# Layer four of the first token chunk in the four layer banks, later attention tiles, masks in two steps, a changed end of layer three

## What was changed

The first chunk's layer four adds up in `M[0..3]`, not in the two score banks, the transpose bank and the output bank; it waits bank by bank for the last readers of layer three, and takes its tiles in the order 0, 2, 1, 3. Steps may reach eight further into layer four. The later tiles start at other steps, the last one at 99 instead of 93. The masks of the four head pairs come in two steps instead of four, and exponentials, sums, normalising and norm steps move with them. The waits at the top of layer four are gone, and the splits of its weights lie at steps. The eight banks of the wide chunk are numbered anew. At the end of the wide chunk's layer three, the first splits for its last layer come in another order on ScalarE and VectorE, and on TensorE the product M4 comes before the second output block.

```diff
-    STEPS = LAST_AT + 8
+    STEPS = LAST_AT + 16
-    S_AT, M_AT, E_AT = 0, (0, 1, 2, 3), (1, 2, 3, 4)
-    I_AT, N_AT, WINDOW_AT, T_AT = (3, 5), (3, 3, 5, 5), 8, (5, 5, 7, 7)
-    PV_AT, SQ_AT, XG_AT, RED_AT = (10, 0), (10, 0), (11, 4), (11, 1)
-    ONES_AT, EPS_AT, POW_AT, SPREAD_AT, XN_AT = (15, 5), (15, 5), (15, 5), (17, 7), (18, 8)
-    BASES = (4, 17, 31, 44, 56, 69, 81, 93)
+    S_AT, M_AT, E_AT = 0, (0, 0, 1, 1), (1, 1, 2, 2)
+    I_AT, N_AT, WINDOW_AT, T_AT = (2, 4), (2, 3, 4, 4), 8, (5, 5, 7, 7)
+    PV_AT, SQ_AT, XG_AT, RED_AT = (10, 0), (10, 0), (11, 3), (11, 1)
+    ONES_AT, EPS_AT, POW_AT, SPREAD_AT, XN_AT = (13, 5), (13, 5), (13, 5), (15, 7), (16, 8)
+    BASES = (4, 17, 31, 45, 59, 72, 85, 99)
...
-        ACC = [SC[0], SC[1], PT, O]
-        Z = [M[0], M[1], M[2], SC[0], SC[1], PT, M[3], O]
+        ACC = [M[0], M[1], M[2], M[3]]
+        Z = [SC[0], SC[1], PT, M[0], M[1], M[2], O, M[3]]
...
             def stage4():
-                pe.wait_ge(masked, NPAIR * NT)
-                pe.wait_ge(pT_even, 2 * NT)
-                pe.wait_ge(pT_odd, 2 * NT)
-                pe.wait_ge(xn_ready, NT - 1)
...
-                        order = [(t, kb) for kb in range(2) for t in range(TILES)]
+                        order = [(t, kb) for kb in range(2) for t in (0, 2, 1, 3)]
...
+                        if kt == 0 and t < TILES - 1:
+                            pe.wait_ge(relu_ready, (F2 - 1, F2, F2 - 2)[t])
+                        if kt == 0 and t == TILES - 1:
+                            pe.wait_ge(squared, NT - 1)
+                            pe.wait_ge(xg_ready, NT - 1)
...
                 for t in (0, 1):
                     out_wide_tile(0, t)
                 m3(last)
-                for t in (0, 1):
-                    out_wide_tile(1, t)
-                for t in (0, 1):
-                    out_wide_tile(2, t)
                 m4(last)
-                for t in (0, 1):
-                    out_wide_tile(3, t)
+                for kt in range(1, KEPT):
+                    for t in (0, 1):
+                        out_wide_tile(kt, t)
...
                 g21(q - 2)
                 if q + 1 < PAIRS:
                     a_high(q + 1)
+                else:
+                    narrow_high(NARROW1)
+                    g_wide_high(0)
                 relu12(q - 1)
                 copy_u2(q)
                 square12(q - 1)
                 if q + 1 < PAIRS:
                     b_high(q + 1)
+                else:
+                    narrow_high(NARROW1 + 1)
                 g22(q - 1)
                 g11(q)
-                g12(q - 1)
-                if q == PAIRS - 2:
-                    g_wide_high(0)
-                    g_wide_high(1)
-                    narrow_high(NARROW1)
-                if q == PAIRS - 1:
-                    g_wide_high(2)
-                    g_wide_high(3)
-                    narrow_high(NARROW1 + 1)
+                if q + 1 < PAIRS:
+                    g12(q - 1)
             copy_u4(PAIRS - 1)
+            g_wide_high(1)
+            relu12(PAIRS - 1)
+            g12(PAIRS - 2)
+            g_wide_high(2)
+            g_wide_high(3)
             g21(PAIRS - 2)
-            relu12(PAIRS - 1)
             square12(PAIRS - 1)
...
-                if q == PAIRS - 2:
+                if q == PAIRS - 1:
+                    narrow_low(NARROW1)
                     g_wide_low(0)
-                    g_wide_low(1)
-                    narrow_low(NARROW1)
-                if q == PAIRS - 1:
-                    g_wide_low(2)
-                    g_wide_low(3)
                     narrow_low(NARROW1 + 1)
```

More of the change, by code:

```diff
@@ L249, in rms_bank @@
         def rms_bank(tau):
-            return M[tau] if tau < 2 else M[2] if tau == NT - 1 else SC[1]
+            return M[tau] if tau < 2 else SC[1]
         def out_bank(tau):
-            return M[3] if tau == 1 or tau >= TILES else O
+            return M[3] if tau == 1 or TILES <= tau < NT - 1 else O
         def up_bank(p, half):
@@ L565, in mean_squares @@
                 pe.wait_ge(masked, NPAIR * (2 if tau < 2 else 4 if tau < TILES else min(tau + 2, NT)))
-                if tau == NT - 1:
-                    pe.wait_ge(relu_ready, F2 - 2)
                 after(pe, xn_ready, tau if tau > 2 else 0)
@@ L1878, in _ @@
             g_low(F2 - 1)
-            w_low(SLOT4 + AHEAD)
             for s in range(LAST_AT, STEPS):
                 attention_steps(s)
-            w_low(SLOT4 + 1 + AHEAD)
+                if s % 4 == 2:
+                    w_low(slot_at(s) + AHEAD)
             x_sum(0)
@@ L1885, in _ @@
             x_sum(2)
-            w_low(SLOT4 + 2 + AHEAD)
             x_part_low(X11, x_rows[:, 0:KH, 0:HT], 1)
@@ L1889, in _ @@
             x_part_low(X22, x_rows[:, KH:KC, HT:WT], 3)
-            w_low(SLOT4 + 3 + AHEAD)
             x_part_low(X_S1, first[:, :, :], 4)
@@ L2013, in _ @@
             relu_square(PAIRS - 1, 22)
+            g_wide_low(1)
+            g_wide_low(2)
             c21(PAIRS - 1)
             relu_square(PAIRS - 1, 21)
+            g_wide_low(3)
             narrow_low(NARROW1 + 2)
@@ L2159, in _ @@
                     w_high(slot_at(s) + AHEAD)
-            w_high(SLOT4 + AHEAD)
             for s in range(LAST_AT, STEPS):
                 attention_steps(s)
-            for n in range(SLOT4 + 1 + AHEAD, SLOTS):
+                if s % 4 == 0:
+                    w_high(slot_at(s) + AHEAD)
+            for n in range(SLOT4 + 4 + AHEAD, SLOTS):
                 w_high(n)
```

## The computation

```python
def _attn_ref(q, k, v):
    k_sum = k.reshape(B, H, nb, 32, D).max(axis=3)
    v_sum = v.reshape(B, H, nb, 32, D).mean(axis=3)
    scores_l = where(|i - j| < 16, scale * q @ k.T, -1e9)
    scores_s = scale * q @ k_sum.T + log(32)
    a = softmax(concatenate([scores_l, scores_s]))
    return a @ concatenate([v, v_sum])

def _moe_ref(x, w_gate, w_val, w_out, rms_g):       # d_model 512, d_ff 1536
    xn = x / sqrt(mean(x * x) + 1e-6) * rms_g
    return silu(xn @ w_gate) * (xn @ w_val) @ w_out

def _moe2_ref(x, w_in, w_out, s, b):                # d_ff 2048
    r = maximum(x @ w_in, 0)
    return (s * r * r + b) @ w_out
```

## Baseline

| | before |
| --- | --- |
| time, median of 3 runs | 627.71 us (627.7 to 627.89) |
| profiled execution: its time | 627.74 us |
| profiled execution: its span | 625.9 us |
| TensorE (PE) busy | 610.6 us, 98% of the span |
| VectorE (DVE) busy | 407.6 us, 65% |
| ScalarE (ACT) busy | 299.2 us, 48% |
| GpSimd (POOL) busy | 107.2 us, 17% |
| mean granted TensorE clock | 0.997 |
| PE in the chain that ended last | 81%, with 11% "issue" and 4% POOL |

### Profiler output for the unedited kernel

How to read it: one execution, slowest core, us unless ns; L and a number is a source line. 1 busy time by engine, 2 the same in 40 slices (tenths; PEclk the granted TensorE clock), 3 DMA queues, 4 the chain that set the end, 5 groups by cost and what they waited for, 6 DMA issues and landing times.

```text
span 625.9 us, 9127 instructions
## 1 busy us (share of the span) xinstructions
PE 610.6 (98%) x3225; PEld 501.5 (80%) x3225; DVE 407.6 (65%) x758; ACT 299.2 (48%) x618; POOL 107.2 (17%) x180
## 2 busy tenths in 40 slices
PE   9999999999997899999999999999999999899997
PEld 5798888878786777888888888888888887788886
DVE  8998767654387667857887878843488785543311
ACT  5865444533455544045454456613158878542211
POOL 6734325246316142000000000000000000000000
PEclk9999999999999989999999999999999999999999
DMA  9961731224332213122212123110202033300003
GB/s 313 294 198 35 244 90 52 88 89 136 107 105 68 68 34 102 63 106 68 64 38 68 53 82 102 34 35 3 99 2 67 35 102 101 96 7 1 0 1 134
DMA packets 25292, 52.88 MB, mean 84 GB/s; under 512 B 7584, under 2 KB 11808, under 8 KB 25248
## 3 DMA queue, kind: packets, MB, share of 16 engines
q1 hardware_dynamic: 24096, 50.21, 25.2%
q10 hardware_dynamic: 1152, 2.10, 0.9%
HBM read 49.16 MB, written 3.15 MB: 84 GB/s over the span
## 4 chain that ended last, share of the span: by engine, by line
PE 81%; issue 11%; POOL 4%; ACT 2%; DVE 1%; DMA 1%; POOLq 0%; ACTq 0%; DVEq 0%
PE mlp L584 11%; PE mlp L585 11%; PE mlp L586 11%; PE scores L584 4%; PE scores L585 4%; PE scores L586 4%; PE mlp L822 2%; PE mlp L821 2%; POOL probs L2054 2%; PE mlp L820 2%; POOL w_hi L2078 2%; PE attn_out L584 1%; PE attn_out L586 1%; PE attn_out L585 1%; PE turns L537 1%
## 5 line engine op out<-in xcount | busy, mean ns | idle before, releaser
L584 PE MATMUL mlp<-x_hi,w_hi 128*128 128x512 f32 (+1 forms) x192 | 71.2, 371 | 0.0
L585 PE MATMUL mlp<-x_lo,w_hi 128*128 128x512 f32 (+1 forms) x192 | 68.7, 358 | 0.0
L586 PE MATMUL mlp<-x_hi,w_lo 128*128 128x512 f32 (+1 forms) x192 | 68.7, 358 | 0.0
L2054 POOL TENSOR_SCALAR probs<-probs,row_inv 128x184 f32<-128x184 f32 x88 | 44.4, 524 | 98.8 <-DVE row_inv L1516 98.8
L584 PE MATMUL mlp<-parts,w_hi 128*128 128x512 f32 x132 | 51.5, 390 | 0.0
L586 PE MATMUL mlp<-parts,w_lo 128*128 128x512 f32 x132 | 51.4, 389 | 0.0
L1476 DVE TENSOR_TENSOR w_lo<-w_raw,w_hi 128x1024 fp32r<-128x1024 f32 x36 | 48.0, 1334 | 2.8 <-POOL w_hi L2078 2.8
L1757 DVE TENSOR_TENSOR hid_rounded<-hid,x_rows_rounded 128x1024 fp32r<-128x1024 f32 x16 | 19.4, 1224 | 45.0 <-ACT x_rows_rounded L1262 45.0
L2078 POOL TENSOR_SCALAR w_hi<-w_raw 128x1024 fp32r<-128x1024 f32 x36 | 41.3, 1152 | 28.6 <-PE mlp L586 17.0
L1024 ACT ACTIVATE probs<-probs,neg_max 128x184 f32<-128x184 f32 x88 | 38.4, 439 | 14.8 <-DVE neg_max L1503 14.5
L584 PEld LDWEIGHTS mlp<-x_hi,w_hi 128*128 128x128 f32 x192 | 36.6, 191 | 6.4 <-issue 1.6
(11 more groups left out here) (318 smaller groups left out, 1586.3 us busy)
## 6 DMA issues: line engine op xcount, KB each, us to landing
w_raw<-in_w_up SPq DMA_DIRECT2D x40, 512.0 KB, 3.5
w_raw<-in_w_down SPq DMA_DIRECT2D x16, 512.0 KB, 3.5
w_raw<-in_w_down SPq DMA_DIRECT2D x8, 384.0 KB, 3.1
w_raw<-in_w_down_pairs SPq DMA_DIRECT2D x6, 512.0 KB, 3.6
qT<-in_q_t SPq DMA_DIRECT2D x11, 256.0 KB, 4.7
kT<-in_k_t SPq DMA_DIRECT2D x4, 464.0 KB, 4.9
kT<-in_k_t SPq DMA_DIRECT2D x4, 400.0 KB, 5.5
v_all<-in_v_win SPq DMA_DIRECT2D x6, 256.0 KB, 6.8
```

The source lines that it names most:

```text
L584: pe.matmul(acc, wh, hi, start=first, stop=False, skip_group_check=onto)
L585: pe.matmul(acc, wh, lo, start=False, stop=False, skip_group_check=onto)
L586: return pe.matmul(acc, wl, hi, start=False, stop=final, skip_group_check=onto)
L2054: last = pool.tensor_scalar(p_h, p_h, row_inv[side(tau)][:, h:h + 1], 0.0, ALU.mult, ALU.add)
```

## A guess before measuring

The prediction took TensorE to bound the kernel, with its matmuls unchanged and only its idle time and clock able to move. Its terms, 6 + 1.5 + 1 - 0.8 = 7.7 us, gave 620.0 us, range 617.6 to 623.6 us.

## On the chip

New time over old: 0.9941, so faster.

The changed kernel takes 624.19 us (median of 4 runs, 623.05 to 625.18) where the kernel before, run beside it, takes 627.8 us (median of 4 runs): a ratio of 0.9941, with a 95% interval of 0.9921 to 0.9962. It is faster by 3.6 us, less than half of the forecast 7.7 us, and the time lies above the stated range.

What follows compares the result with a forecast made beforehand.

Steps and rivals of the forecast that it cites:

- 6 of 7.1 us of waits for probabilities: Mostly layer three, before TensorE's transposes: masks and exponentials in two steps, earlier sums and later tile starts gain 6 us.
- The clock: Behind one 1.52 us wait for probabilities, TensorE's clock had fallen; without the long wait about 1.5 us should come back.
- The end of the wide layer three: M3's 1.8 us wait for a ScalarE copy goes, but TensorE may wait for later splits; 1 us gained.
- New waits: 0.8 us lost to waits for the ReLU at layer four's start and for weight splits behind the later last tile.

## Afterwards

### Why the prediction was wrong in size

**Direction and place were right.** TensorE's matmuls stayed as they were, and what moved was its idle time in layers three and four of the first chunk. The main cause of the measured gain of 3.6 us is that masks, exponentials and row sums of a tile come earlier, together with starts of the tiles that suit them: normalising starts 8.3 us after tile 10's scores instead of 10.6 us, and TensorE's waits for probabilities fell from 7.1 to 4.0 us. With the new steps inside a tile but the old starts the kernel took 627.07 us in the median, with the new starts but the old steps 634.0 us, with both changed 624.19 us. Where the clock held, the new steps with the old starts took 624.72 us, so the steps carry most of the gain and the starts add to it. The changed end of the wide layer three alone gave 627.45 us against 627.66 us.

**The step that failed: 6 of 7.1 us of waits for probabilities.** I forecast that earlier masks, exponentials and sums would remove 6 us of these waits; only 3.1 us came. I looked only at how early the row sums come and took no account of how long GpSimd's normalising behind them (the probabilities times the inverse row sums, four instructions for half a tile) takes. Such an instruction of 0.42 us takes 0.83 to 0.9 us when one of VectorE's square or low-half instructions runs beside it, and 1.9 us when a weight split on VectorE follows. Tile 10's two halves took 3.10 and 3.93 us, and its last transposes waited 1.75 us. With three of VectorE's weight splits replaced by an instruction of the same 1.21 us that reads one tensor (and the low halves of these weights left out), the two halves of the tile took 2.04 and 2.87 us, this wait was 0.69 us, the waits for probabilities were 1.8 us in all, and the kernel took 621.01 us. So 2.2 of the 2.9 us that were missing come from this delay. With the second row sums formed two steps earlier instead, the second half still took 3.93 us and the last transposes still waited 1.55 us, so late sums were not what held this tile. The delay could have been read in the trace of the kernel before: GpSimd's instructions for the second half of its tile 10 took 3.58 us. The Trainium skill states it on the page "SBUF — State Buffer", in the section "Who interferes with whom": a VectorE instruction with two SBUF inputs contends with a GpSimd instruction that reads SBUF, the loser is fully blocked, and a `tensor_reduce` on trn2 never contends. The traces agree, with 1.9 us against 0.41 us.

**The clock: 1.5 us forecast, nothing gained.** I read in the kernel before that the clock fell to its lower level behind a wait, with matmuls 0.43 us apart, and counted the lost time as a gain. There it cost next to nothing. The slow stretch lay between the two halves of tile 11, from about 219.2 to 222.6 us. Tile 10 in the same trace had the same work at the full clock, and GpSimd's rows for the two tiles have the same lengths. The transposes of both tiles in the kernel before, from the last ones of the first half to the last ones of the second:

```profile
192.65 0.52 PE L537 MATMUL attn_out<-ident,probs 128*128 128x128 f32 x3 [0.27 <-POOL probs L2054]
...
197.39 0.52 PE L537 MATMUL turns<-ident,probs 128*128 128x128 f32 x3 [1.25 <-POOL probs L2054]
198.18 0.52 PE L537 MATMUL attn_out<-ident,probs 128*128 128x128 f32 x3 [0.27 <-POOL probs L2054]
...
218.47 0.52 PE L537 MATMUL attn_out<-ident,probs 128*128 128x128 f32 x3 [0.27 <-POOL probs L2054]
...
223.38 0.49 PE L537 MATMUL turns<-ident,probs 128*128 128x128 f32 x3
223.99 0.52 PE L537 MATMUL attn_out<-ident,probs 128*128 128x128 f32 x3
```

At the full clock TensorE waited 1.25 + 0.27 us for GpSimd and needed 5.53 us from the first to the last of these rows; at the lower clock it did not wait and needed 5.52 us. The run times bear this out: beside the experiments the kernel before took 627.51, 627.51, 627.57, 627.58 and 628.12 us with a mean clock of 1.0, and 627.66 us in the median of fifteen executions with 0.997. Three of these fifteen took 628.9 to 629.2 us, and five executions with 0.994 or 0.995 took 628.96 to 629.55 us, so slow stretches at other places may cost time in this kernel too; none of these was profiled. In the changed kernel the slow stretch lies behind tile 10's last transposes, with no wait near that could absorb it, and there it costs its full price: 624.91 and 625.18 us with a mean clock of 0.997, 623.05 and 623.47 us with 1.0. So the term was not only mis-sized; the change turned a nearly free loss into one that costs 1.8 us in half of its runs. Where the wait of 1.75 us became shorter, with the sums earlier or with the one-tensor instruction, the mean clock was 0.999 or 1.0 in every run, and part of the 2.5 and 3.2 us by which these kernels are faster than the changed one is that.

**The end of the wide layer three: 1 us forecast, 0.5 us in the traces.** I expected the wait of 1.8 us for a copy on ScalarE to go and smaller waits for weight splits to come. The wait for the copy went. The low halves for the output blocks then came late twice, by 0.97 and 0.83 us; I had named that wait and set it too small.

**New waits: 0.8 us forecast, 2.0 us measured.** I had named the ReLU at the start of layer four and weight splits held up by the later last tile; neither made TensorE wait. One wait, of 0.9 us, is at the start of layer four, but of another kind: the transposes of the last tile wait for a copy that stands behind the last high half on ScalarE, which itself waited 2.04 us for a square that stands behind a weight split on VectorE. In the run that moved this split two steps later (and another split with it), this wait was gone. The other, 1.1 us, I had not seen: tile 8's norm waits for a power on GpSimd that stands behind tile 9's normalising and a weight split. With the second row sums earlier it was gone.

**The sum again.** Forecast 6 + 1.5 + 1 - 0.8 = 7.7 us. From the two profiled executions, both with a slow stretch: 3.1 + 0 + 0.5 - 2.0 = 1.6 us. A wait of 0.3 us before the last tile's mean square went besides, and TensorE's idle time fell by 1.9 us in all. The spans differ by 2.5 us; the other 0.6 us is in its modelled busy time and is not explained. Half of the runs of the changed kernel have no slow stretch and are 1.8 us faster, and the median of the times, 3.6 us lower, lies between.

What stays open is why the starts matter so much with the old steps (634.0 us). About 10.2 us at the lower clock, against 3.4 us, are part of it, with 11.2 us of waits for probabilities. The new starts give more odd first steps, and so other neighbours in the two-step rhythm of ReLU, square and split work; no run moved one start alone. Nor did a run change the banks of layer four or the norm steps alone, so their share of the gain is not known.

### What to carry to other kernels

Before you count on an engine being early, look at the durations of its instructions one by one where it matters, not at their median: here GpSimd instructions that read SBUF were held up by VectorE instructions with two SBUF inputs beside them. Place such pairs apart, or give one of them a form with one input, and check where the rest of the queue then slides. A slow or late stretch on the bounding engine costs only what the next wait does not absorb, so before a loss of clock is counted as a gain, see whether a wait on another engine follows it. Starts and offsets of a woven pipeline are one choice: changed singly they gave 627.1 and 634.0 us, together 624.2 us. And sort the runs by their mean clock before you compare medians: at 0.999 to 1.0, the first of these took 624.7 us and the last 623.1 and 623.5 us.

### What the runs showed of the hardware

- A GpSimd instruction of 0.42 us that reads SBUF took 1.90 to 1.91 us where a low-half instruction and then a split of 1.22 us, each with two SBUF inputs, ran on VectorE; it ended 0.2 us after the split, so it did not get in between the two. Under a maximum of 1.21 us over one tensor it took 0.41 us.
- It goes the other way as well: a tiny row-sum instruction of VectorE, 0.16 us otherwise, took 1.02 us beside a weight split on GpSimd.
- TensorE's clock fell to its lower level, 1.2 GHz, from about 202.7 to 206.1 us of the changed kernel's trace. Behind that wait of 1.75 us it fell in some executions of the kernel and not in others: the mean clock is 0.997 in two of four and 1.0 in two. (Only one of them is profiled; that the other one fell at the same place is taken from its equal mean clock and time.) Behind a wait of 1.55 us, in the kernel with earlier sums, the mean clock was 1.0 in four of four.
- The fall cost next to nothing where TensorE waited for GpSimd next (5.52 us between two groups of transposes, 5.53 us at the full clock) and 1.8 us where it did not.
